# Order of VectorE's work and place of the row scatters in an attention stage run in pairs of steps

## What was changed

VectorE: in pair (i, i+1) the maximum of step i now comes before the reciprocal of step i-1, which used to end the pair before; place_first moves to the next pair, behind that reciprocal. find_experts, find_slots and, after the reciprocal of step i, keep_rows move forward inside their pair. TensorE: in the pair of steps 4 and 5 the flips of steps 2 and 3 come at the end, as in every other pair, and not between the two scores. GpSimd: the scatters of the first three row tiles follow the divisions of steps 17, 19 and 20 (before: 17, 18, 19), each waiting only for its own rows.

```diff
--- before.py
+++ after.py
@@ -109,9 +109,9 @@
         ROWS_AT[max(first - first % 2, max(ROWS_AT, default=0) + 2)] = t
     FOUND_AT = max(step for step, t in GATE_AT.items() if t < GROUPS[0][1])
     CHOSEN_AT = FOUND_AT - FOUND_AT % 2 + 2
-    SCATTER_FROM = CHOSEN_AT + LAG_V + 1
-    assert STEPS % 2 == 0 and STRIDED == LAG_V + 1
-    assert GROUPS[2][1] == NT and LOOP_TILES + 2 == GROUPS[1][1] and SCATTER_FROM + GROUPS[0][1] < STEPS
+    SCATTER_AT = {CHOSEN_AT + LAG_V + 1: 0, CHOSEN_AT + LAG_V + 3: 1, CHOSEN_AT + LAG_V + 4: 2}
+    assert STEPS % 2 == 0 and FOUND_AT % 2 == 0
+    assert GROUPS[2][1] == NT and LOOP_TILES + 2 == GROUPS[1][1] and len(SCATTER_AT) == GROUPS[0][1] and max(SCATTER_AT) < STEPS
 
     ROW_BANK = [0] * LOOP_TILES + [2] * 3 + [1, 2]
     assert len(ROW_BANK) == NT
@@ -515,12 +515,12 @@
                 g.tensor_tensor(prob[0:R, s, :, 0:C], prob[0:R, s, :, 0:C],
                                 row_inv[0:R, s, :].unsqueeze(2).to_broadcast([R, HALF_H, C]),
                                 ALU.mult).then_inc(normed, 1)
-                if i == SCATTER_FROM:
+                if i in SCATTER_AT:
+                    t = SCATTER_AT[i]
                     pool.wait_ge(slot_ready, 1)
-                    pool.wait_ge(x_kept_a, kept_by_act(GROUPS[0][1] - 1))
-                    pool.wait_ge(x_kept_v, kept_by_dve(GROUPS[0][1] - 1))
-                if SCATTER_FROM <= i < SCATTER_FROM + GROUPS[0][1]:
-                    scatter(i - SCATTER_FROM)
+                    pool.wait_ge(x_kept_a, kept_by_act(t))
+                    pool.wait_ge(x_kept_v, kept_by_dve(t))
+                    scatter(t)
 
             ps = Step()
 
@@ -1005,29 +1005,31 @@
                  .then_inc(max_known, 1)
 
             for i in range(0, STEPS, 2):
+                m = i - LAG_V
                 find_max(i)
+                if i >= 2:
+                    invert(i - 1)
+                if m - 2 == CHOSEN_AT:
+                    place_first()
                 find_max(i + 1)
-                m = i - LAG_V
                 if m == min(GATE_AT) - min(GATE_AT) % 2:
                     small_steps()
                 if m >= 0:
                     keep_att(m)
+                if m == FOUND_AT:
+                    dve.wait_ge(vstep, st.value)
+                    find_experts(slice(*GROUPS[0]))
                 if m == CHOSEN_AT:
                     choose_first()
+                    find_slots(slice(*GROUPS[0]))
                 invert(i)
                 if m >= 0:
                     keep_att(m + 1)
+                if ROWS_AT.get(m, 0) % 2:
+                    keep_rows(ROWS_AT[m])
                 if i >= LAG_T:
                     keep_prob(i - LAG_T + 1)
-                invert(i + 1)
-                if m == FOUND_AT - FOUND_AT % 2:
-                    dve.wait_ge(vstep, st.value)
-                    find_experts(slice(*GROUPS[0]))
-                if m == CHOSEN_AT:
-                    find_slots(slice(*GROUPS[0]))
-                    place_first()
-                if ROWS_AT.get(m, 0) % 2:
-                    keep_rows(ROWS_AT[m])
+            invert(STEPS - 1)
 
             dve.wait_ge(logit_done, 1)
             step(w.tensor_tensor(logits[:, LOOP_TILES:LOOP_TILES + 2, :], bank[3][:, 0:2 * E].rearrange("p (t e) -> p t e", e=E),
@@ -1476,9 +1478,6 @@
             for i in range(0, STEPS, 2):
                 m = i - LAG_V
                 score(i)
-                if m == 0:
-                    flip_prob(i - LAG_T)
-                    flip_prob(i - LAG_T + 1)
                 score(i + 1)
                 if m >= 0:
                     if m >= 2:
@@ -1489,7 +1488,7 @@
                     weigh(m + 1)
                 if m in ROWS_AT:
                     flip_rows(ROWS_AT[m], bank[0])
-                if i >= LAG_T and m != 0:
+                if i >= LAG_T:
                     flip_prob(i - LAG_T)
                     flip_prob(i - LAG_T + 1)
```

## What the kernel has to compute

```python
def attention(q, k, v):                      # B 2, H 8, S 576, D 64
    scores = q @ k.T / sqrt(D)               # heads 0-3: local mask of 32; heads 4-7: strided mask (pos % 32)
    attn = softmax(where(mask, scores, -1e9))
    return attn @ v                          # -> x, 1152 tokens x 512
def moe(x):                                  # 8 experts, top 1
    logits = x @ w_gate + modality_bias[modality_id]
    e_idx, gate_w = argmax(logits), softmax(logits)[e_idx]
    out[e_idx == e] = gate_w * (relu(x[e_idx == e] @ w1[e]) @ w2[e])   # w1 512x1024, w2 1024x512
def moe2(x):                                 # 4 experts, all tokens
    out += p[:, e:e+1] * (relu(x @ u1[e]) @ u2[e])
```

## The kernel as it stood

| | |
|---|---|
| time, median of 3 runs | 615.57 us (614.39 to 616.34) |
| profiled execution, its own time | 614.62 us |
| its span | 612.9 us |
| TensorE busy, whole span | 597.9 us (98%) |
| VectorE busy | 350.6 us (57%) |
| ScalarE busy | 217.8 us (36%) |
| GpSimd busy | 301.6 us (49%) |
| attention stage | about 5 to 72 us of the span |

### Profiler output for the unedited kernel

How to read it: one execution, slowest core, us unless ns; L and a number is a source line. 1 busy time by engine, 2 the same in 40 slices (tenths; PEclk the granted TensorE clock), 3 DMA queues, 4 the chain that set the end, 5 groups by cost and what they waited for, 6 DMA issues and landing times.

```text
span 612.9 us, 10261 instructions
## 1 busy us (share of the span) xinstructions
PE 597.9 (98%) x3617; PEld 525.7 (86%) x3618; DVE 350.6 (57%) x714; ACT 217.8 (36%) x543; POOL 301.6 (49%) x286
## 2 busy tenths in 40 slices
PE   7998999999999999999999999999999999999996
PEld 4897878888888889899899899899899899899894
DVE  6789777139893213684554554554554654654553
ACT  7575742248893322223123132132132132131130
POOL 5344521361210009539997846846757647646005
PEclk9899899999999999999999999999999999999999
DMA  8905636837971102002212112112012011020004
GB/s 239 228 37 185 230 104 225 291 102 249 339 286 19 30 21 70 1 0 70 70 68 71 35 34 70 36 35 68 19 49 68 10 58 48 21 69 0 0 0 154
DMA packets 25116, 56.83 MB, mean 93 GB/s; under 512 B 6784, under 2 KB 7808, under 8 KB 25088
## 3 DMA queue, kind: packets, MB, share of 16 engines
q1 hardware_dynamic: 16656, 32.06, 15.9%
q0 software_dynamic: 6848, 21.52, 10.6%
q10 hardware_dynamic: 1584, 2.88, 1.5%
HBM read 49.10 MB, written 7.36 MB: 92 GB/s over the span
## 4 chain that ended last, share of the span: by engine, by line
PE 88%; DVE 4%; ACT 2%; POOL 2%; issue 1%; DMA 1%; SPq 0%; POOLq 0%
PE bank L1665 30%; PE bank L1636 29%; PE bank L1560 10%; PE bank L1546 10%; ACT prob L679 2%; PE bank L1535 2%; POOL out L643 1%; PE bank L1430 1%; PE bank L1458 1%; PE bank L1523 1%; DVE row_max L1002 1%; PE bank L1529 1%; PE bank L1443 1%; PE bank L1372 1%; PE bank L1390 1%
## 5 line engine op out<-in xcount | busy, mean ns | idle before, releaser
L1290 DVE SCALAR_TENSOR_TENSOR acc<-bank,meta_s,acc 128x512 f32<-128x512 f32 x135 | 100.9, 749 | 62.1 <-PE bank L1665 62.1
L1665 PE MATMUL bank<-u_hi,h_hi 128*128 128x512 f32 x288 | 112.4, 390 | 0.0
L1665 PE MATMUL bank<-u_lo,h_hi 128*128 128x512 f32 x288 | 112.2, 390 | 0.0
L1665 PE MATMUL bank<-u_hi,h_lo 128*128 128x512 f32 x288 | 112.2, 390 | 0.0
L1337 DVE SCALAR_TENSOR_TENSOR h_lo<-bank,h_hi 128x288 fp32r<-128x288 f32 x112 | 51.0, 455 | 44.7 <-ACT h_hi L835 22.9
L1636 PE MATMUL bank<-x2T_hi,u_hi 128*128 128x288 f32 x232 | 68.5, 295 | 0.0
L1636 PE MATMUL bank<-x2T_lo,u_hi 128*128 128x288 f32 x232 | 68.5, 295 | 0.0
L1636 PE MATMUL bank<-x2T_hi,u_lo 128*128 128x288 f32 x232 | 68.4, 295 | 0.0
L823 ACT COPY part_p<-bank 128x288 f32<-128x288 f32 x28 | 11.2, 400 | 157.9 <-PE bank L1636 157.9
L1636 PE MATMUL bank<-t_hi,u_hi 128*128 128x288 f32 x224 | 66.2, 296 | 0.0
L1636 PE MATMUL bank<-t_lo,u_hi 128*128 128x288 f32 x224 | 66.1, 295 | 0.0
(11 more groups left out here) (237 smaller groups left out, 1228.3 us busy)
## 6 DMA issues: line engine op xcount, KB each, us to landing
w_raw<-in_moe_w SPq DMA_DIRECT2D x20, 1024.0 KB, 7.4
u_raw<-in_moe_w POOLq DMA_DIRECT2D x16, 512.0 KB, 3.7
u_raw<-in_moe_w POOLq DMA_DIRECT2D x16, 256.0 KB, 3.2
u_raw<-in_moe_w POOLq DMA_DIRECT2D x32, 128.0 KB, 2.9
x_tile<-x_by_expert ACTq DMA_DIRECT2D x11, 256.0 KB, 2.7
x_by_expert<-zero_row SPq DMA_DIRECT2D x10, 256.0 KB, 2.8
qT<-in_qT SPq DMA_DIRECT2D x3, 576.0 KB, 5.8
kT<-in_kT SPq DMA_DIRECT2D x6, 288.0 KB, 7.7
```

The source lines that it names most:

```text
L1290: w.scalar_tensor_tensor(out=acc[:, t, :], in0=bank[Z_BANK[i]][:], scalar=meta_s[:, t, bass.ds(e + 1, 1)], in1=acc[:, t, :], op0=ALU.mult, ...
L1665: last = t_.matmul(bank[Z_BANK[i]][:], lhs[:, c, ts], rhs[page][:, c, :], start=c == 0 and k == 0, stop=c == 1 and k == 2)
```

## Measured

The edit saved 1.4% of the run time.

The changed kernel takes 606.89 us (606.3 to 607.74), against 615.96 us (614.39 to 617.2) for the kernel before beside it: ratio 0.9855 (95% interval 0.9829 to 0.9882), 1.45% or about 9 us faster. I had forecast 612.1 us, at best 610.0. The profiled execution took 606.3 us, its span 604.5 us (before 612.9).

The account below looks back on a forecast made before the run. TensorE was taken as nearly the bound in the attention stage, with savings there passed on to the end. From 615.6 us, 2.2 for the start and 1.3 for VectorE's order came off: 612.1 us, range 610.0 to 615.0.

Parts of the forecast that it names:

- the term for VectorE's order: Attention stage: next maximum before last reciprocal, routing one copy earlier; a third of TensorE's 4.0 us idle time, 1.3 us won.
- The start by the flips: TensorE, steps 4 and 5: with flips 2 and 3 moved behind, score 5 fits into the idle stretch; 2.2 us won.
- The late third scatter: GpSimd: third scatter about 3 us later than 60.66, its rows just in time for the first expert tile; no charge.
- The strongest way to the other side: Late divisions cost TensorE 0.4 us in each of ten pairs, third scatter 1 us: 618.4 us; chance of slower 0.06.

## Afterwards

### Why the prediction was wrong

The direction was right, the size was not: 3.5 us forecast, about 9 measured.

**The main cause of the measured outcome** is that VectorE takes the maximum of the next pair ahead of the last reciprocal. With that half of its order alone, flips, scatters and routing as before, the kernel took 610.26 us, ratio 0.9909 (0.9892 to 0.9925), 5.6 of the 9 us. With that half alone undone in the changed kernel it took 610.18 us, ratio 0.9922 (0.9897 to 0.9947), against 0.9865 (0.9841 to 0.9889): 3.5 us lost, with no more time at the lower clock. The two may differ because flips and routing shorten some of the same waits. The reciprocal of step i-1 waits for ScalarE's step i-1, so in the old order ScalarE could not have its next maximum before it was idle: it waited 1.58 us at step 2, and 2.96, 2.59 and 2.10 us at steps 16, 18 and 20. With the maxima alone the wait at step 2 was 0.20 us, those at steps 18 and 20 were 1.41 and 1.00 us; at step 16, where routing stands in front of the maximum, it stayed at 2.81. In that trace TensorE's idle time from 12 to 90 us fell by 2.9 us, and the 6.8 us that it had run at the lower clock (1.2 GHz) ran at full clock: about half of what that execution gained came by the clock.

**The step that failed** was the size of the term for VectorE's order, 1.3 us where it measured 5.6. I put TensorE's idle time from 20 to 35 and from 46 to 72 us at 4.0 us and took a third of it, 1.3 us, without a reason for a third. In the changed kernel idle time there fell to 0.25 us (0.07 + 0.18 + 0.00), so that nearly all of it was to be had; with the maxima alone it fell to 1.7 us. The clock had no term at all. The idle waits at the end of the stage (1.27 us for the exponential of step 18, 1.01 us for that of step 20) could each have been followed back to ScalarE's wait for a maximum. I also counted VectorE's order only from 20 us on. It acts at the start as well: with the maxima alone the time from the score of step 4 to that of step 6 fell from 8.0 to 5.6 us.

**The start by the flips, forecast 2.2 us.** TensorE's part alone gave 2.0 us (613.5 us, ratio 0.9967, 0.9952 to 0.9982), or 3.0 us against the kernel before with the same added assertion (ratio 1.0016), which all these test kernels carry. That the number fits is luck, as the reckoning was another. In the trace the score of step 6 came 3.3 us earlier, because in the kernel before TensorE's clock was low behind the idle time: from 16.2 to 19.6 us it ran at 1.2 GHz, and the eight products of score 5 took 1.80 us where they take 1.04 at 2.4 GHz. I had read the 1.80 us as the length of the work. About half of that was lost again in this trace at the end of the stage, where the lower clock held longer. With the flips put back in the changed kernel it took 609.58 us (0.9911 against 0.9865), 2 to 3 us more.

**The late third scatter, charged nothing.** Right for the usual execution: with the new places of the scatters alone it took 614.88 us, ratio 0.9997 (0.9985 to 1.0009). "Just to fit" was right too: one execution of the changed kernel waited 1.07 us for the first expert tile. But an execution with VectorE's new order and the old places of the scatters waited 0.89 us for it, so the late place is not the only reason.

**The strongest way to the other side**, that reciprocals behind a maximum make GpSimd's divisions late by 0.4 us in each pair. It did not come about: from the score of step 6 to that of step 20 the changed kernel takes 0.70 us less, since TensorE, busy for 14.93 of the 15 us from 20 to 35, sets the pace there and shows no wait for a division.

**Where the gain of 9 us comes from**, by the traces: 4.3 us from the score of step 4 to that of step 6, 0.7 in the seven pairs behind, 3.7 from the score of step 20 to the gates. TensorE's idle time falls by 6.0 us, its time at the lower clock by 3.4. The parts alone (flips, VectorE's whole order, scatters) have the ratios 0.9967, 0.9918 (0.9889 to 0.9947) and 0.9997 to the original, multiplied 0.9882. Each taken against the kernel before with the assertion (1.0016), they multiply to 0.9835, against 0.9849 for the changed kernel. So within the intervals the parts add up to the whole.

**What stays open:** why nine dummy matmuls in the idle stretch won 1 to 2 us in 4 of 12 executions, in one of which the trace shows the full clock kept, and nothing in the others; why the clock at the start was low behind idle stretches of 0.8 and 0.5 us with VectorE's whole part alone, and full behind 0.8 and 0.7 us with the maxima alone, so that the part of the gain that is the clock changes from one execution to the next; and whether the 1 to 2 us that routing and scatters each seem to be worth are real, as the intervals overlap.

### What to carry to other kernels

In a chain of engines that is run in pairs, follow each idle stretch of the limiting engine back to the operation that another engine issues too late, and ask first whether that operation stands in program order behind one that waits for the very engine it feeds. Here such a loop cost 0.8 us at most in seven steady pairs, where the limiting engine had work in hand, and most of its price at the start and the end, where it had not. Read the duration of a matmul together with the granted clock: behind the gap of 2 us came a second price, and in most traces closing the gap gave back both. Compare a part of a change with a control that carries the same extra code, since an addition of 0.1% is as large as a small part.

### What the runs showed of the hardware

**A small VectorE operation held by GpSimd.** Timeline of VectorE in the kernel before:

```profile
52.70 1.04 DVE L924 TENSOR_SCALAR slot<-slot_f 128x3 uint32<-128x3 f32 x1
```

and of GpSimd in the same stretch:

```profile
52.69 1.04 POOL L515 TENSOR_TENSOR prob<-prob,row_inv 96x512 f32<-96x512 f32 x1 [0.31 <-ACT xtok L661]
```

Three elements per partition take 1.04 us and end with the division; the same operation takes 0.17 us in the changed kernel, where no division runs beside it. Of the 17 multiplies behind the maxima from 20 to 62 us some were held in the same way (up to 812 ns, median 169), the maxima themselves, read from PSUM, were not (686 ns at most, median 674), and a reduction of the same size from SBUF was not either (152 to 158 ns). The Trainium skill, page "SBUF — State Buffer", section "SBUF: two separate sides", says that VectorE and GpSimd share a pair of ports, taken for a whole instruction by GpSimd or by a VectorE operation that uses two ports or has two inputs in SBUF; the page "VectorE: DVE Perf Modes", in its tier table, gives reductions only the plain mode. The runs agree with both.

**The clock falls without an idle stretch, too.** In the changed kernel TensorE's busy time is 1.00 us in each of these windows of 1 us (columns as in the windows above):

```profile
55.00:56.00 1.00, 1.00 (x10) 0.96 (x11) 0.95 (x3) 1.00 (x2) 0.83 (x2) 1.00 1.03 360
56.00:57.00 1.00, 1.00 (x12) 0.83 (x11) 0.95 (x2) 0.28 (x1) 0.98 (x2) 0.82 1.01 373
57.00:58.00 1.00, 1.00 (x16) 0.88 (x12) 0.96 (x2) 0.36 (x1) 1.00 (x2) 0.50 1.09 420
```

Each of the three windows is full; the clock (third figure from the right) is 1.00, 0.82 and 0.50 of full. What ran ahead were transposes and 16 gate matmuls of 8 columns, with one idle stretch of 0.18 us. Similar work from 31 to 35 us kept the full clock, so this is not explained.
